# Reciprocal of the gates' real parts in single batches of 384 columns, with all engine orders reordered

## The diff under test

The reciprocal is issued for one batch at a time in all chunks; the product with the imaginary part still takes two batches from chunk 1 on and waits for the second one's reciprocal. Beside it the call lists of all five engines (DMA issue, GpSimd, ScalarE, VectorE, TensorE) are in another order. The set of the other steps, and their shapes, is the same. The diff, cut to the reciprocal and to the first part of the lists of VectorE, TensorE and ScalarE:

```diff
         def invert(c, b):
-            here = batches(c, b)
-            for x in range(here.start, here.stop):
-                dve.wait_ge(a_loaded[x], 16 * (c + 1))
+            dve.wait_ge(a_loaded[b], 16 * (c + 1))
             if c:
-                dve.wait_ge(cosine_ready, pairs_upto(c - 1, here.stop - 1))
-            nc.vector.reciprocal(theta[:, here], a_in[:, here, 0]).then_inc(inverted, 1)
+                dve.wait_ge(cosine_ready, pairs_upto(c - 1, b))
+            nc.vector.reciprocal(theta[:, b], a_in[:, b, 0]).then_inc(inverted, 1)
         def tangent(c, b):
             here = batches(c, b)
-            dve.wait_ge(inverted, pairs_upto(c, b))
+            dve.wait_ge(inverted, upto(c, here.stop - 1))
...
-        sp.wait_ge(inverted, pairs_upto(NCH - 1, B - 1))
+        sp.wait_ge(inverted, B * NCH)
```

VectorE's list:

```diff
         invert(0, 1)
+        turns(0, 0)
         tangent(0, 1)
-        turns(0, 0)
         invert(0, 2)
         tangent(0, 2)
+        turns(0, 1)
         invert(0, 3)
-        turns(0, 1)
+        turns(0, 2)
+        invert(1, 0)
+        weigh_q(0, 0)
         weigh_k(0, 0)
-        weigh_q(0, 0)
+        turn_k(0, 0)
         turn_q(0, 0)
-        turn_k(0, 0)
-        turns(0, 2)
+        invert(1, 1)
+        update(0, 0)
+        invert(1, 2)
+        weigh_q(0, 1)
+        mask(0, 0, 0)
+        turn_q(0, 1)
+        mask(0, 0, 1)
+        weigh_k(0, 1)
+        turn_k(0, 1)
         tangent(0, 3)
-        update(0, 0)
-        invert(1, 0)
+        weigh_q(0, 2)
+        weigh_k(0, 2)
+        tangent(1, 0)
         turns(0, 3)
-        tangent(1, 0)
-        weigh_k(0, 1)
-        mask(0, 0, 0)
-        mask(0, 0, 1)
...
```

TensorE's list:

```diff
         sum_angles(0, 0)
-        sum_logs(0, 0)
         sum_angles(0, 1)
         sum_angles(0, 2)
+        sum_logs(0, 0)
+        pe.wait_ge(pads_ready, 3)
+        updates(0, 0)
         pe.wait_ge(consts_ready, CONSTS)
         transpose(0, 0, 0)
         transpose(0, 0, 1)
-        pe.wait_ge(pads_ready, 3)
-        updates(0, 0)
         sum_logs(0, 1)
         scores(0, 0, 0)
...
```

ScalarE's list:

```diff
         epsilon(0, 0)
+        fold(0, 0)
+        logarithms(0, 1)
+        nc.scalar.preload_act_table_set("trig_and_small")
+        cosine(0, 0)
+        sine(0, 0)
+        angle(0, 1)
+        square(0, 2)
         capped(0, 0)
-        logarithms(0, 1)
-        fold(0, 0)
-        square(0, 2)
+        capped(0, 1)
+        angle(0, 2)
+        square(0, 3)
+        fold(0, 1)
+        cosine(0, 1)
+        sine(0, 1)
+        nc.scalar.preload_act_table_set("natural_log_exp_and_others")
+        logarithms(0, 2)
+        shrinkage(0, 0)
+        growth(0, 0)
...
-        nc.scalar.preload_act_table_set("trig_and_small")
-        sine(0, 0)
-        cosine(0, 0)
-        angle(0, 1)
-        square(0, 3)
-        angle(0, 2)
-        nc.scalar.preload_act_table_set("natural_log_exp_and_others")
-        shrinkage(0, 0)
-        logarithms(0, 2)
-        growth(0, 0)
...
```

More of the change, by code:

```diff
@@ L522, in sp_program @@
         load_gates(1, 1)
+        load_gates(1, 2)
         load_qk(1, 0)
-        load_gates(1, 2)
+        load_qk(1, 1)
+        load_v(1, 0)
         load_gates(1, 3)
+        load_qk(1, 2)
+        load_gates(2, 0)
         load_carry(1)
         load_fillers()
-        load_gates(2, 0)
-        load_qk(1, 1)
-        load_v(1, 0)
         load_gates(2, 1)
         load_gates(2, 2)
+        load_last(0)
+        load_qk(1, 3)
+        load_gates(2, 3)
         load_v(1, 1)
[L534 to L537, removed]
         load_carry(2)
@@ L559, in sp_program @@
         load_v(2, 3)
+        load_first(2)
+        load_qk(3, 1)
         load_gates(4, 3)
-        load_qk(3, 1)
-        load_first(2)
+        load_last(2)
         load_qk(3, 2)
-        load_last(2)
+        load_carry(4)
         load_qk(3, 3)
@@ L732, in pool_program @@
         log_magnitude(3, 3)
+        magnitude(4, 0)
+        magnitude(4, 1)
         decay(2, 0)
@@ L753, in pool_program @@
         decay(3, 3)
+        magnitude(5, 2)
+        magnitude(5, 3)
+        send(2)
         log_magnitude(5, 0)
@@ L900, in act_program @@
+        logarithms(0, 2)
+        shrinkage(0, 0)
+        growth(0, 0)
+        fold(0, 2)
+        nc.scalar.preload_act_table_set("trig_and_small")
+        cosine(0, 2)
+        nc.scalar.preload_act_table_set("natural_log_exp_and_others")
+        logarithms(0, 3)
+        epsilon(0, 1)
+        epsilon(0, 2)
         copy_out(0, 0, 0)
         square(1, 0)
-        angle(0, 3)
-        sine(0, 1)
+        shrinkage(0, 1)
+        growth(0, 1)
+        epsilon(0, 3)
         copy_out(0, 0, 1)
-        sine(0, 2)
@@ L906, in act_program @@
-        nc.scalar.preload_act_table_set("natural_log_exp_and_others")
-        shrinkage(0, 1)
+        capped(0, 2)
         logarithms(1, 0)
         epsilon(1, 0)
-        growth(0, 1)
-        fold(0, 2)
-        nc.scalar.preload_act_table_set("trig_and_small")
+        capped(0, 3)
+        capped(1, 0)
+        shrinkage(0, 2)
+        growth(0, 2)
+        keep_x(0, 0)
+        nc.scalar.preload_act_table_set("trig_and_small")
+        angle(0, 3)
+        copy_out(0, 1, 0)
+        sine(0, 2)
@@ L913, in act_program @@
+        square(1, 2)
+        copy_out(0, 1, 1)
+        angle(1, 0)
+        copy_x(0, 0)
         sine(0, 3)
-        keep_x(0, 0)
-        angle(1, 0)
-        cosine(0, 2)
         fold(0, 3)
         cosine(0, 3)
[L919 to L925, removed]
+        copy_out(0, 2, 0)
         nc.scalar.preload_act_table_set("natural_log_exp_and_others")
-        shrinkage(0, 2)
@@ L928, in act_program @@
-        growth(0, 2)
+        logarithms(1, 2)
+        copy_out(0, 2, 1)
         shrinkage(0, 3)
-        logarithms(1, 2)
+        growth(0, 3)
         epsilon(1, 2)
-        growth(0, 3)
-        keep_x(0, 1)
         capped(1, 2)
-        square(2, 0)
-        copy_out(0, 2, 0)
         nc.scalar.preload_act_table_set("trig_and_small")
         angle(1, 2)
-        copy_out(0, 2, 1)
+        square(2, 0)
+        keep_x(0, 1)
+        copy_x(0, 1)
+        square(2, 2)
         fold(1, 0)
@@ L941, in act_program @@
         cosine(1, 0)
-        copy_x(0, 1)
         sine(1, 0)
-        square(2, 2)
+        fold(1, 2)
         copy_out(0, 3, 0)
+        cosine(1, 2)
+        keep_x(0, 2)
         sine(1, 2)
-        fold(1, 2)
-        cosine(1, 2)
         nc.scalar.preload_act_table_set("natural_log_exp_and_others")
         logarithms(2, 0)
+        epsilon(2, 0)
         copy_out(0, 3, 1)
-        epsilon(2, 0)
-        keep_x(0, 2)
+        logarithms(2, 2)
+        epsilon(2, 2)
+        copy_x(0, 2)
@@ L1024, in act_program @@
         copy_out(2, 1, 1)
-        square(4, 2)
         fold(3, 0)
+        logarithms(4, 0)
+        epsilon(4, 0)
+        capped(4, 0)
         nc.scalar.preload_act_table_set("trig_and_small")
         cosine(3, 0)
+        sine(3, 0)
         keep_x(2, 0)
-        sine(3, 0)
+        fold(3, 2)
         nc.scalar.preload_act_table_set("natural_log_exp_and_others")
-        logarithms(4, 0)
-        epsilon(4, 0)
-        keep_x(2, 1)
-        capped(4, 0)
-        copy_x(2, 0)
+        growth(3, 0)
@@ L1037, in act_program @@
+        shrinkage(3, 0)
+        square(4, 2)
+        growth(3, 1)
+        copy_x(2, 0)
+        keep_x(2, 1)
+        gate_sums(1)
+        growth(3, 2)
+        copy_out(2, 2, 0)
+        shrinkage(3, 1)
+        shrinkage(3, 2)
+        copy_out(2, 2, 1)
         logarithms(4, 2)
+        growth(3, 3)
         epsilon(4, 2)
-        gate_sums(1)
-        copy_out(2, 2, 0)
+        copy_x(2, 1)
+        shrinkage(3, 3)
         nc.scalar.preload_act_table_set("trig_and_small")
         angle(4, 0)
-        copy_out(2, 2, 1)
@@ L1044, in act_program @@
[L1044 to L1049, removed]
         copy_out(2, 3, 0)
-        growth(3, 2)
-        shrinkage(3, 1)
-        shrinkage(3, 2)
+        sine(3, 2)
+        cosine(3, 2)
+        copy_out(2, 3, 1)
         capped(4, 2)
[L1055 to L1058, removed]
@@ L1059, in act_program @@
-        cosine(3, 2)
-        sine(3, 2)
+        square(5, 0)
         keep_x(2, 2)
         copy_x(2, 2)
-        square(5, 0)
-        copy_out(3, 0, 0)
-        angle(4, 2)
[L1066 to L1072, removed]
+        nc.scalar.preload_act_table_set("natural_log_exp_and_others")
+        factors(3)
+        logarithms(5, 0)
@@ L1073, in act_program @@
+        fold(4, 0)
+        capped(5, 0)
+        copy_out(3, 0, 0)
+        epsilon(5, 0)
+        keep_x(2, 3)
+        copy_out(3, 0, 1)
+        nc.scalar.preload_act_table_set("trig_and_small")
+        cosine(4, 0)
+        sine(4, 0)
+        angle(4, 2)
         copy_x(2, 3)
         square(5, 2)
-        fold(4, 0)
         copy_out(3, 1, 0)
-        nc.scalar.preload_act_table_set("trig_and_small")
-        cosine(4, 0)
+        keep_x(3, 0)
+        nc.scalar.preload_act_table_set("natural_log_exp_and_others")
@@ L1079, in act_program @@
```

(361 more changed lines are left out.)

232 lines of the change are left out of this document (92 added, 140 removed).

## The computation

```python
mag = np.sqrt(a_re * a_re + a_im * a_im)
scale = np.minimum(mag, 0.999) / (mag + 1e-06)
a_re_n, a_im_n = (a_re * scale, a_im * scale)
for t in range(S):
    new_re = ar * S_re - ai * S_im
    new_im = ar * S_im + ai * S_re
    S_re, S_im = (new_re + einsum(k[t], v[t]), new_im)
    y[:, :, t] = einsum(q[t], S_re)
# then x = y as (B*S, H*D); x = _moe_ref(x, ...); out = _moe2_ref(x, ...)
# each picks one expert per token: out = gate * (relu(x @ w1[e]) @ w2[e])
```

## The kernel as it stood

| what | value |
|---|---|
| time, median of 3 runs | 969.42 us (968.83 to 969.67) |
| the profiled execution's own time | 968.93 us |
| its span | 967.0 us |
| its granted TensorE clock, mean | 0.991 |
| TensorE matmul (PE) busy | 926.5 us, 96% of the span |
| VectorE (DVE) busy | 512.4 us, 53% |
| ScalarE (ACT) busy | 320.7 us, 33% |
| GpSimd (POOL) busy | 172.1 us, 18% |

### One profiled run, no edit

The page is one execution under the profiler, slowest core; times in us unless marked ns, Lnnn a source line. Parts: engine busy times, 40 slices in busy tenths (PEclk is TensorE's granted clock), DMA queues, the critical chain, the costliest instruction groups (busy, mean ns, idle before and its releaser), DMA issues. The chain is left out here.

```text
span 967.0 us, 15277 instructions
## 1 busy us (share of the span) xinstructions
PE 926.5 (96%) x5170; PEld 740.1 (77%) x5170; DVE 512.4 (53%) x1599; ACT 320.7 (33%) x514; POOL 172.1 (18%) x213
## 2 busy tenths in 40 slices
PE   3787999999999999999999999999999999999998
PEld 1676988899998777778777877787787777777785
DVE  8798998998644767656765676663111110111010
ACT  7898959886432111112111211120010101101110
POOL 5334143514121101010101010101101000101001
PEclk9798999999999999999999999999999999999999
DMA  6423242323074758676767686687778777877770
GB/s 214 123 84 106 83 148 72 115 63 91 27 243 143 271 180 268 209 241 227 254 196 230 228 259 193 224 273 222 268 247 278 232 242 266 285 247 242 263 236 17
DMA packets 74693, 188.88 MB, mean 195 GB/s; under 512 B 44966, under 2 KB 54669, under 8 KB 64248
## 3 DMA queue, kind: packets, MB, share of 16 engines
q1 hardware_dynamic: 69112, 173.69, 56.4%
q0 software_dynamic: 5504, 14.22, 3.9%
HBM read 169.58 MB, written 20.92 MB: 197 GB/s over the span
## 5 line engine op out<-in xcount | busy, mean ns | idle before, releaser
L2527 PE MATMUL cum<-e_xT,e_w_sb 128*128 128x256 f32 (+1 forms) x1920 | 331.7, 333 | 0.0
L2543 PE MATMUL sc<-e_w_sb,e_hT 128*128 128x384 f32 x992 | 329.3, 487 | 0.0
L2527 PEld LDWEIGHTS cum<-e_xT,e_w_sb 128*128 128x128 f32 x1920 | 299.2, 191 | 34.1
L2543 PEld LDWEIGHTS sc<-e_w_sb,e_hT 128*128 128x128 f32 x992 | 186.2, 190 | 119.0
L2354 ACT ACTIVATE e_hT<-cum 128x512 f32<-128x512 f32 x124 | 74.0, 597 | 399.5 <-PE cum L2527 399.5
L2411 DVE CUSTOM_DVE_ANT_0 e_product<-e_xs_sb,e_gwb 128x384 f32<-128x384 f32 x279 | 135.8, 552 | 0.0
L2476 DVE SCALAR_TENSOR_TENSOR e_xs_sb<-sc,e_xs_sb 128x384 f32<-128x384 f32 x31 | 19.0, 614 | 197.4 <-PE sc L2543 197.2
L2485 POOL DMA_INDIRECT rows_dram<-e_xs_sb,e_slot x31 | 34.3, 1108 | 297.8 <-DVE e_slot L2448 294.4
L2491 POOL DMA_INDIRECT out_x<-e_xs_sb,e_token x31 | 30.5, 983 | 276.5 <-DVE e_xs_sb L2476 194.6
L1756 PE MATMUL yp<-v_in,prob 128*128 128x96 f32 x384 | 71.9, 282 | 5.7 <-DVE prob L1280 5.7
L2387 DVE STREAM_TRANSPOSE e_xT<-e_xq 128x768 f32<-128x768 f32 (+1 forms) x40 | 31.7, 794 | 70.5 <-DMA e_xq<-rows_dram 70.5
(11 more groups left out here) (290 smaller groups left out, 899.1 us busy)
## 6 DMA issues: line engine op xcount, KB each, us to landing
e_w_sb<-in_moe_w SPq DMA_DIRECT2D x80, 1536.0 KB, 7.3
a_in<-in_a SPq DMA_DIRECT2D x24, 384.0 KB, 3.7
qk_in<-in_qk SPq DMA_DIRECT2D x24, 384.0 KB, 3.7
e_xq<-rows_dram SPq DMA_DIRECT2D x88, 96.0 KB, 5.9
e_xs_sb<-rows_dram SPq DMA_DIRECT2D x31, 193.0 KB, 6.1
v_in<-in_v SPq DMA_DIRECT2D x24, 192.0 KB, 2.6
rows_dram<-filler SPq DMA_DIRECT2D x20, 193.0 KB, 2.6
e_xq<-rows_dram SPq DMA_DIRECT2D x72, 48.0 KB, 5.4
```

The lines of the kernel that those rows point to most:

```text
L2527: last = nc.tensor.matmul(hp[:, i % 2, (f % w) * n * P:(f % w + 1) * n * P], w1_sb[:, k % 2, c, f * P:(f + 1) * P], xT[:, k % 2, c, 0:n * ...
L2543: last = nc.tensor.matmul(yp[g % 2], hT[:, f, t * P:(t + 1) * P], w2_sb[:, k % 2, f, :], start=(f == 0), stop=(f == KF - 1))
```

## Measured

The kernel now needs 0.62% more time.

The changed kernel takes 975.70 us (median of 5 runs, 973.51 to 976.83) against 969.42 us: a ratio of 1.0062, with a 95% interval of 1.0051 to 1.0073. It is slower by 6.3 us where 968.0 us, slightly faster, had been forecast, and it lies outside the range that ended at 972.2 us. The profiled execution has a span of 974.9 us; it is the slowest of the five (976.83 us), so what its trace shows is 7.9 us of loss where the medians differ by 6.3 us.

What follows compares the result with a forecast made beforehand. The prediction took TensorE to bound the kernel, busy for 926.5 of 967.0 us. From 969.4 us it took 0.7 us for the start and 0.7 us for later small waits, giving 968.0 us, range 963.8 to 972.2 us.

Steps and rivals of the forecast that it cites:

- Only the first 200 us can win or lose time: TensorE, gapless from about 230 us on: only its idle time and low clock in the first 200 us could change.
- the sum: Whole kernel: 969.4 us less 0.7 us at the start and 0.7 us in later small waits, giving 968.0 us.
- The split costs 1.4 us of VectorE's time: VectorE's reciprocals: a pair takes 4.943 us, two halves 5.086, so ten pairs add 1.4 us, mostly where TensorE doesn't wait.
- The start is delayed by 3.3 us and wins 4.0 us back at the first mask: First state update and transposes about 3.3 us later; VectorE's shorter work before the first mask returns 4.0 us; wins about 0.7.
- The way to the other side: Chunk 1's reciprocal before the first q and k weighing: first transposes slip 2.5 to 5 us further, ending near 972.5 us.
- the chance given to the slower side: Whole kernel: a chance of 0.28 that it gets slower by over 0.2%.
- Shorter blocks shave 0.7 us from later waits: Shorter blocks on VectorE should shave the later small waits, put at 0.7 us.
- A longer gap brings another stretch of low clock: TensorE's clock: a gap longer than before adds a low-clock stretch, a shorter one removes one; hence the wide range.

## Afterwards

### Why the prediction was wrong

The main cause of the slowdown of 6.3 us (969.42 to 975.70 us) is the new orders, and the largest single part is one collision between VectorE and GpSimd at 232 us. GpSimd's list sends the rows of chunk 2 ahead of the four sums of log magnitudes of chunk 5 and waits 27.53 us for their slot numbers, so the sums start at 231.92 us, where they started at 215.96 us before. VectorE's product of decays, a 96 x 32 instruction of two SBUF inputs, starts at 232.11 us and takes 3.71 us, where it took 0.17 us before. The logits behind it are read 3.3 us late, TensorE waits 2.67 us for their PSUM bank, and the next matmuls run at half clock (eight score matmuls took 1.92 us, against 1.06 us at full clock). With that one send moved back the kernel took 971.95 us, and with GpSimd left alone and VectorE's list rearranged so that no such instruction stands in the way it took 971.91 us, each 2.7 us above the old kernel beside it: about 3.6 of the 6.3 us either way. The split reciprocal is not the cause: split in the old orders the kernel took 969.56 us, against 969.26 us for the old kernel beside it.

Point by point:

- *Only the first 200 us can win or lose time, since TensorE has no gap behind them.* This is the step that failed. That TensorE was gapless from 200 us on described the old orders. The diff gave all five engines new lists up to the end of the attention, and the new ones made a gap of 2.67 us at 237 us, in the part that had been put at nothing, with a granted clock of 0.93 from 228 to 252 us (1.00 before). Within the first 200 us they made another that the sum had no term for, of 1.54 us at 180 us, with 0.93 from 168 to 192 us. VectorE was busy for 27.04 of 30.00 us and ScalarE for 22.26 us between 200 and 230 us before the change: TensorE's full row had little slack behind it, and a full row of the bottleneck doesn't say how close its suppliers are.
- *The split costs 1.4 us of VectorE's time and nothing of the whole.* Right. The 24 halves take 60.7 us after, where ten pairs and four halves took 59.6 us before, 1.1 us more, and the split alone gave a ratio of 1.0002 (0.9992 to 1.0011).
- *The start is delayed by 3.3 us and wins 4.0 us back at the first mask, 0.7 us in all.* Both sizes were off: the first state update was done on VectorE 2.2 us later, and between it and the first mask 2.4 us came back (4.7 us, against 7.1 us before). The first shrinkage came at 21.52 us, 2.0 us later than the 19.48 us of before, but VectorE was then in the reciprocal of chunk 1 (21.54 to 24.08 us) and weighed q only at 24.00 us. The first mask came at 34.40 us, 0.25 us earlier and not 0.7 us, and the first output was transposed at 47.18 us, 0.6 us later. Together the first 48 us lost about half a microsecond.
- *The way to the other side: the reciprocal of chunk 1 ahead of the first weighing delays the first transposes by a further 2.5 to 5 us, which nothing returns, ending near 972.5 us.* The first half happened: the transposes started at 28.73 us, 6.0 us later than the 22.74 us of before, in part because the state update now goes ahead of them. The second half didn't: the first mask, 0.25 us early, had it back. So the kernel was slower for another reason, and the chance given to the slower side was no foresight of it. The stated range, up to 972.2 us, didn't even hold the 972.5 us of this rival.
- *Shorter blocks shave 0.7 us from later waits.* Within the new orders the halves do help: with them paired again the kernel took 982.01 us. But the orders lost more than the halves gave, and what the halves alone saved against the kernel before can't be told apart.
- *A longer gap brings another stretch of low clock.* It did at 180 and 237 us in the changed kernel, and that is most of the half of the traced loss which isn't idle time: the same matmuls kept TensorE busy 3.97 us longer, beside 3.99 us more of idle time. It isn't so at every gap: with the send moved back a gap of 1.56 us at 180 us left the granted clock at 1.00 (168 to 192 us). The prediction had the clock in the range alone, not in the sum.

What is left is 1.9 us: with GpSimd's send and ScalarE's square of chunk 5 both moved back the kernel took 971.15 us against 969.23 us. In its trace the first output of chunk 1 is transposed at 107.23 us, against 105.11 us before, so the lag of 2.1 us is there by then. From 50 to 110 us TensorE waits as long as before (about 10 us in both), but the granted clock between 72 and 96 us is 0.72 in the changed kernel, 0.86 before. (From 24 to 48 us it is the other way round, 0.93 against 0.79, and over the first 110 us the mean is 0.92 in both, so the clock alone doesn't explain the lag.) Three waits stand close there in the changed kernel, with another behind them:

```profile
71.67 1.13 PE L1764 MATMUL yp<-v_in,prob 128*128 128x96 f32 x8 [1.57 <-DVE prob L1278]
73.75 0.52 PE L1790 MATMUL tp<-ident,x_row 128*128 128x128 f32 x3 [0.96 <-ACT qkT L850]
81.01 2.90 PE L1698 MATMUL cum<-loga,tri_mid 128*128 128x384 f32 x4 [1.97 <-ACT grow L828]
87.12 0.35 PE L1708 MATMUL cum<-ident,ends 12*96 12x12 f32 x4 [2.36 <-DMA ends<-loga]
```

The four sums at 81.01 us take 2.90 us, where four such sums took 1.46 us at 66.01 us, at full clock. That the rest of the loss is made by about 107 us is read from the traces; no run took it away, and its cause stays open.

### What to carry to other kernels

- A bottleneck engine without gaps is a property of one order. When a change rewrites the lists of its suppliers, the gapless part is at risk too, and its suppliers' busy shares there say how much.
- Where one engine's instructions come in a run without waits between them (here four sums on GpSimd, 3.84 us), look for what VectorE has to do in that time with two inputs from SBUF; a tiny instruction on the critical path is as exposed as a large one, and moving one reader ahead of it only moves the wait (with the logits ahead the kernel took 976.54 us). Either engine's list can be changed to part them.
- Judge a merged change piece by piece: here the split in the old orders was neutral (ratio 1.0002), the new orders with paired reciprocals cost 1.25%, and both together 0.62%.

### What the runs showed of the hardware

Elsewhere a VectorE instruction of two SBUF inputs that met GpSimd's sums was held for less than one of them: in the changed kernel the product of decays took 0.98 us at 90.64 us and the carry at 89.14 us 1.57 us instead of 0.94 us, and the sums were stretched too (with the send moved back GpSimd's four took 5.28 us and not 3.84 us), as if the engines took turns. At 232 us it was held for the whole run: 3.71 us, across four GpSimd sums of 0.96 us each, and with the logits' read moved ahead of it, so that it started 1.7 us into the run, for 2.21 us, again to the run's end. With the reciprocals paired again in the new orders it was held once more to the run's end: it started at 239.67 us, 2.6 us into a run of sums of 3.86 us, and took 1.32 us. The sums were back to back in all three cases and began while VectorE was in a reciprocal. What decides between taking turns and being held to the end wasn't tried. In five runs the changed kernel lay between 973.51 and 976.83 us, the old one between 968.83 and 969.67 us, so such a hold, or the low clock behind it, may also differ from run to run; that wasn't shown.

On this pair the Trainium skill, "SBUF — State Buffer", section "Who interferes with whom", says that a DVE (VectorE) instruction with two SBUF inputs contends with a GpSimd instruction that reads SBUF. The Trainium skill, "SBUF — State Buffer", section "SBUF: two separate sides", says that the one which starts first has the shared port pair for the whole instruction. The traces agree as to which instructions meet: the mask at 227.84 us with the send moved back (0.68 us) and the two roundings of the angles at 233.82 and 234.81 us with VectorE's list rearranged (0.96 us each), which read at most one input from SBUF, ran beside GpSimd's sums and weren't held. As to the length, the hold measured here went over four GpSimd instructions and not one, and the measurement decides.

The granted clock fell to half of full speed, 1.2 GHz, at the 2.67 us gap: the eight score matmuls at 239.32 us took 1.92 us, against 1.06 us for eight at 217.43 us in the kernel before. With the gap gone, in the kernel with VectorE's list rearranged, the granted clock of 228 to 252 us was 1.00. But with the logits' read moved ahead of the product it was 1.00 there too, in spite of a gap of 1.95 us, so a gap of this size doesn't always bring a stretch of low clock.
